# A chain of attention and two expert layers: TensorE forms the low parts of the turned w3, GpSimd takes more of the splits and products

**Trace summary.** The page is one execution under the profiler, slowest core; times in us unless marked ns, Lnnn a source line. Parts: engine busy times, 40 slices in busy tenths (PEclk is TensorE's granted clock), DMA queues, the critical chain, the costliest instruction groups (busy, mean ns, idle before and its releaser), DMA issues.

```text
span 946.5 us, 19770 instructions
## 1 busy us (share of the span) xinstructions
PE 891.6 (94%) x8468; PEld 759.0 (80%) x8468; DVE 481.2 (51%) x754; ACT 398.8 (42%) x724; POOL 53.0 (6%) x54
## 2 busy tenths in 40 slices
PE   5776978899999999999999999999999999999998
PEld 5775866677887887788878888888888888888887
DVE  3869644885579458845965444353222222213122
ACT  2433365535553764457455545563222222222221
POOL 1002100110012001100110000000000000000000
PEclk8878887989999999999999999999999999999999
DMA  9836075106210630171021002403020202010101
GB/s 198 202 89 184 27 184 74 34 2 94 66 35 3 111 81 2 21 138 36 2 41 52 2 2 89 178 1 100 0 67 1 67 1 67 1 34 1 34 0 34
DMA packets 75367, 55.78 MB, mean 59 GB/s; under 512 B 55056, under 2 KB 63760, under 8 KB 74768
## 3 DMA queue, kind: packets, MB, share of 16 engines
q1 hardware_dynamic: 73808, 50.85, 22.7%
q10 hardware_dynamic: 1472, 3.67, 1.6%
HBM read 41.81 MB, written 12.68 MB: 58 GB/s over the span
## 4 chain that ended last, share of the span: by engine, by line
PE 67%; DVE 9%; issue 3%; ACT 1%; DVEq 0%
PE bank L1456 11%; PE bank L1455 11%; PE bank L1454 10%; PE bank L1188 10%; PE bank L1190 10%; PE bank L1189 10%; PE bank L1122 2%; DVE leaf_scores L932 2%; PE bank L1104 1%; DVE gated L1036 1%; DVE y_rows L1025 1%; DVE state L1014 1%; DVE g_lo L521 1%; DVE products L464 1%; PE bank L1156 1%
## 5 line engine op out<-in xcount | busy, mean ns | idle before, releaser
L1424 DVE TENSOR_TENSOR product<-bank,a_copy 128x512 f32<-128x512 f32 x48 | 33.2, 692 | 221.8 <-PE bank L1456 221.8
L1188 PE MATMUL bank<-x_hi,w_in_hi 128*128 128x512 f32 x288 | 117.3, 407 | 1.8 <-DVE x_lo L1030 1.6
L1188 PE MATMUL bank<-g_hi,w_out_hi 128*128 128x512 f32 x288 | 118.0, 410 | 0.0
L1190 PE MATMUL bank<-g_hi,w_out_lo 128*128 128x512 f32 x288 | 113.8, 395 | 0.0
L1189 PE MATMUL bank<-g_lo,w_out_hi 128*128 128x512 f32 x288 | 113.7, 395 | 0.0
L1190 PE MATMUL bank<-x_hi,w_in_lo 128*128 128x512 f32 x288 | 113.5, 394 | 0.0
L1189 PE MATMUL bank<-x_lo,w_in_hi 128*128 128x512 f32 x288 | 113.5, 394 | 0.0
L1456 PE MATMUL bank<-y_hi,w_lo 128*128 128x512 f32 x288 | 112.7, 391 | 0.0
L1455 PE MATMUL bank<-y_lo,w_hi 128*128 128x512 f32 x288 | 112.7, 391 | 0.0
L1454 PE MATMUL bank<-y_hi,w_hi 128*128 128x512 f32 x288 | 112.0, 389 | 0.0
L811 ACT ACTIVATE g_hi<-gated 128x512 fp32r<-128x512 f32 x96 | 60.9, 634 | 119.6 <-DVE gated L1036 119.5
(11 more groups left out here) (129 smaller groups left out, 1475.5 us busy)
## 6 DMA issues: line engine op xcount, KB each, us to landing
v_rows<-in_v_dram SPq DMA_DIRECT2D x96, 48.0 KB, 2.3
middle<-middle_out SPq DMA_DIRECT2D x6, 768.0 KB, 3.7
f_raw<-in_f_logit_dram SPq DMA_DIRECT2D x44, 96.0 KB, 3.6
kq_raw<-in_k_dram SPq DMA_DIRECT2D x40, 96.0 KB, 5.0
kq_raw<-in_q_dram SPq DMA_DIRECT2D x40, 96.0 KB, 3.2
out_dram<-out_rows SPq DMA_DIRECT2D x10, 384.0 KB, 4.1
w_in_raw<-in_moe_w_in_dram SPq DMA_DIRECT2D x3, 1024.0 KB, 6.9
w_out_raw<-in_moe_w_out_dram SPq DMA_DIRECT2D x4, 768.0 KB, 7.9
```

Of the source, the lines that this page charges most:

```text
L1188: nc.tensor.matmul(o, w[0], b[0], start=first, stop=False)
L1190: return nc.tensor.matmul(o, w[1], b[0], start=False, stop=last_)
L1424: nc.vector.tensor_tensor(pf[:, f % RING], b_bank[f % 2][:, 0:GROUP], af[:, f % 2], ALU.mult)\
```

**Old kernel.**

| what | value |
|---|---|
| time, median of 3 runs | 947.86 us (947.73 to 949.67) |
| time of the profiled execution | 948.23 us |
| its span | 946.5 us |
| TensorE matmuls busy (PE) | 891.6 us, 94% |
| VectorE busy (DVE) | 481.2 us, 51% |
| ScalarE busy (ACT) | 398.8 us, 42% |
| GpSimd busy (POOL) | 53.0 us, 6% |
| mean granted TensorE clock | 0.969 |

**Reference program.**

```python
def _attn_ref(q, k, v, f_logit):            # (4, 8, 768, 48) each
    f = 1.0 / (1.0 + np.exp(-f_logit))
    for t in range(S):
        state = f[:, :, t, :, None] * state + np.einsum('bhd,bhe->bhde', k[:, :, t], v[:, :, t])
        y[:, :, t] = np.einsum('bhd,bhde->bhe', q[:, :, t], state)

x = attn_out.transpose(0, 2, 1, 3).reshape(B * S, H * D)      # (3072, 384)
h = x @ w_in                                                  # (384, 2048)
g = np.where(h >= 1, h, np.where(h <= -1, 0.0, (h + 1) ** 2 / 4))
x = g @ w_out                                                 # (2048, 384)
h = (x @ w1) * (x @ w2) @ w3                                  # (384, 1024) twice, (1024, 1024)
out = h @ w_last                                              # (1024, 384)
```

**Change tried.** TensorE gets a matrix of minus one on the diagonal. For each half of a block of w3 it still turns four tiles into a PSUM bank, and ScalarE copies them out as the high part. Then TensorE writes the bank anew: minus the high part (one matmul over 512 columns), plus the same four tiles turned once more by plain matmuls against the identity, added in PSUM. ScalarE copies the result out as the low part, where VectorE made it by a subtraction; the next load of w3's rows is issued after that. Among the low parts of the gated rows, GpSimd takes five of sixteen in a round (one before); it takes seven of fourteen low parts of the weights (none before) and two of four of the last weight (none before). Of the nine leaf products of a unit it takes one in unit 0 (none before), four in unit 1 (two before) and six in every other (one before). The tables of places are new.

```diff
--- before.py
+++ after.py
@@ -104,6 +104,7 @@
         gt = place("gated", [P, GATED, UNIT])
         g = [place(f"g_{n}", [P, RING, UNIT], F32R) for n in ("hi", "lo")]
         ident = place("ident", [P, P])
+        minus = place("minus_ident", [P, P], F32R)
         masks = place("masks", [P, HALF], I32)
         place("masks_rest", [P, P - HALF], I32)
 
@@ -200,6 +201,7 @@
                 "y_first_in"))
         wl_lo = [ctx.enter_context(nc.semaphore(f"w_last_lo_{n}")) for n in ("gpsimd", "vector")]
         joined_out = ctx.enter_context(nc.semaphore("joined_out"))
+        low_left = ctx.enter_context(nc.semaphore("low_left"))
         given["first"].update(second)
         y_first_hi = ctx.enter_context(nc.semaphore("y_first_hi"))
         y_first_lo = ctx.enter_context(nc.semaphore("y_first_lo"))
@@ -244,20 +246,20 @@
         main_steps += [(kind, n) for n in range(LEVELS) for kind in ("q_next", "k_next")]
 
         MAIN_AT = {
-            None: (29, 29, 29, 30, -5, -4, -3, -3, -4, -2, -2, -1, -1, 3, 6, 9, 13, 14, 17, 18, 15, 20, 17, 18, 22, 24, 3, 3, 6, 6, 9, 9),
-            0: (51, 51, 53, 54, 15, 15, 16, 18, 16, 19, 20, 22, 22, 24, 27, 31, 35, 36, 39, 41, 38, 44, 41, 43, 46, 50, 24, 24, 27, 27, 31, 31),
-            1: (28, 29, 30, 31, 4, 4, 4, 4, 1, 6, 6, 6, 6, 8, 8, 14, 17, 18, 20, 21, 18, 23, 21, 22, 25, 26, 8, 8, 11, 13, 14, 15),
+            None: (29, 30, 30, 31, -4, -1, 0, 1, -4, -1, -1, -1, 0, 4, 7, 9, 11, 14, 17, 18, 15, 20, 17, 18, 22, 26, 6, 6, 7, 7, 9, 9),
+            0: (51, 52, 54, 54, 16, 19, 19, 22, 21, 25, 25, 25, 25, 25, 28, 32, 36, 37, 39, 41, 40, 46, 42, 44, 48, 53, 28, 28, 31, 31, 32, 32),
+            1: (28, 29, 29, 31, 3, 3, 6, 6, 0, 4, 5, 5, 6, 8, 8, 15, 17, 19, 20, 22, 19, 23, 20, 21, 25, 26, 8, 8, 8, 13, 15, 15),
         }
         LEAF_AT = {
-            None: (8, 8, 14, 14, 14, 16, 18, 18, 21, 21, 23, 23, 15, 15, 16, 19, 19, 22, 22, 24, 24, 17, 20, 25),
-            0: (4, 2, 7, 18, 18, 7, 8, 9, 15, 18, 18, 18, 18, 21, 21, 21, 21, 21, 21, 23, 23, 7, 9, 10),
-            1: (24, 27, 32, 31, 31, 32, 35, 35, 37, 37, 40, 40, 31, 32, 32, 35, 35, 39, 39, 41, 42, 33, 35, 43),
+            None: (8, 8, 14, 14, 14, 15, 18, 18, 21, 21, 21, 23, 14, 16, 17, 19, 20, 22, 23, 24, 27, 17, 20, 26),
+            0: (1, 0, 5, 21, 21, 5, 6, 6, 11, 15, 16, 16, 23, 24, 24, 24, 24, 24, 24, 24, 24, 5, 8, 10),
+            1: (27, 28, 32, 33, 34, 34, 37, 37, 40, 40, 41, 41, 32, 34, 34, 37, 38, 40, 41, 42, 46, 36, 38, 53),
         }
-        ON_VECTOR = {None: (0, 1, 2, 3, 4, 5, 6, 8,), 0: (0, 1, 2, 3, 4, 5, 6, 7, 8,), 1: (0, 1, 2, 3, 4, 6, 7,)}
-        LAST_ON_VECTOR, GPSIMD_LOWS, GPSIMD_PIECES = (0, 1, 2, 3,), (6,), ()
-        LAST_AT = 15
-        JOIN_AT = (10, 16, 18, 19, 22, 23, 20, 23, 23, 24, 24, 25, 29, 31, 32, 32, 28, 32, 33, 33, 34, 32, 36, 38, 39, 40, 36, 40, 42, 42, 43, 44, 44, 45, 45, 46, 46, 46, 47, 47)
-        PIECE_AT = (45, 45, 50, 58, 60, 63, 63, 65, 67, 67, 67, 73, 77, 86)
+        ON_VECTOR = {None: (1, 2, 6,), 0: (0, 1, 2, 3, 4, 5, 6, 7,), 1: (1, 4, 5, 6, 7,)}
+        LAST_ON_VECTOR, GPSIMD_LOWS, GPSIMD_PIECES = (0, 2,), (2, 6, 7, 8, 10,), (1, 2, 3, 7, 10, 11, 12,)
+        LAST_AT = 16
+        JOIN_AT = (10, 12, 15, 16, 16, 16, 22, 22, 19, 22, 22, 24, 24, 26, 25, 26, 29, 29, 30, 31, 28, 34, 32, 32, 34, 34, 34, 36, 34, 34, 38, 39, 38, 40, 40, 40, 40, 40, 41, 43, 44, 45, 47, 47, 47, 47, 47, 47)
+        PIECE_AT = (42, 46, 49, 55, 57, 58, 58, 58, 58, 63, 63, 75, 83, 87)
         main_places = sorted((ROUND * (u - 1) + at if u else FIRST + at, n, u)
                              for u in range(UNITS) for n, at in enumerate(MAIN_AT.get(u, MAIN_AT[None])))
 
@@ -318,9 +320,9 @@
 
             return [(leaf_steps[n], u) for at, n, u in leaf_places if at // 1 == pos]
 
-        join_steps = [("turn", 0)]
+        join_steps = [("turn", 0), ("rest", 0)]
         for t in range(T2):
-            join_steps += [("turn", t + 1)] * (t + 1 < T2) + [("join", t, part) for part in range(JOIN_PARTS)]
+            join_steps += [("turn", t + 1), ("rest", t + 1)] * (t + 1 < T2) + [("join", t, part) for part in range(JOIN_PARTS)]
 
         def joins_at(pos):
 
@@ -776,7 +778,7 @@
                         if later(u):
                             wait(act, "h_mm", u - 1, T1)
                         else:
-                            act.wait_ge(turned, 2 * T2)
+                            act.wait_ge(low_left, 2 * T2)
                         nc.scalar.activation(x[0][:, :, n * P:(n + 1) * P], bank[:, 0:DM].rearrange("p (k t) -> p k t", k=KD),
                                              ACT.Copy).then_inc(sems["x_hi"], 1)
 
@@ -841,6 +843,11 @@
                     if t >= 2:
                         act.wait_ge(joined, t - 1)
                     nc.scalar.activation(turned_rows(0, t, half), h_bank[half][:], ACT.Copy).then_inc(turned_hi, 1)
+
+            def turned_low(t):
+                for half in range(2):
+                    act.wait_ge(low_left, 2 * t + half + 1)
+                    nc.scalar.activation(turned_rows(1, t, half), h_bank[half][:], ACT.Copy).then_inc(turned_lo, 1)
                 if t + 4 < T2:
 
                     act.dma_start(w3s[:, t % 4], w3[(t + 4) * P:(t + 5) * P, :]).then_inc(w3_in[t % 4], 16)
@@ -855,6 +862,8 @@
                 for step in joins_at(pos):
                     if step[0] == "turn":
                         turned_high(step[1])
+                    elif step[0] == "rest":
+                        turned_low(step[1])
                     elif step[2] == JOIN_PARTS - 1:
                         joined_copy(step[1])
                 for n in pieces_at(pos):
@@ -880,6 +889,8 @@
             load_leaf(act, 0, f_logit, f_raw, "f_in", (1,))
             load_leaf(act, 0, k, first_k, "k_in", (1,))
             load_leaf(act, 0, q, first_q, "q_in", (1,))
+            act.wait_ge(constants, 3)
+            nc.scalar.activation(minus[:], ident[:], ACT.Copy, scale=-1.0).then_inc(turned_hi, 1)
             for pos in range(FIRST, ROUND * UNITS):
 
                 if pos >= 0 and pos % 2 == 0:
@@ -1040,18 +1051,9 @@
                 if i not in GPSIMD_LOWS:
                     low_part(dve, nc.vector, i, u)
 
-            def turned_low(t):
-                for half in range(2):
-                    dve.wait_ge(turned_hi, 2 * t + half + 1)
-                    nc.vector.tensor_tensor(turned_rows(1, t, half), h_bank[half][:],
-                                            turned_rows(0, t, half).bitcast(F32), ALU.subtract).then_inc(turned_lo, 1)
-
             def weights(pos):
                 if pos == FIRST + LAST_AT:
                     low_last(dve, nc.vector, True)
-                for step in joins_at(pos):
-                    if step[0] == "turn":
-                        turned_low(step[1])
                 for n in pieces_at(pos):
                     if n not in GPSIMD_PIECES:
                         low_weights(dve, nc.vector, n)
@@ -1202,6 +1204,17 @@
                                                    ident[:])
                     last.then_inc(turned, 1)
 
+            def rest_of(t):
+
+                for half in range(2):
+                    pe.wait_ge(turned_hi, 2 * t + half + 2)
+                    nc.tensor.matmul(h_bank[half][:], minus[:], turned_rows(0, t, half), start=True, stop=False)
+                    for j in range(T2 // 2):
+                        kk = half * T2 // 2 + j
+                        last = nc.tensor.matmul(h_bank[half][:, j * P:(j + 1) * P], w3s[:, t % 4, kk * P:(kk + 1) * P], ident[:],
+                                                start=False, stop=j == T2 // 2 - 1)
+                    last.then_inc(low_left, 1)
+
             def join(t, part):
 
                 if t == 0:
@@ -1244,7 +1257,7 @@
 
             def weights(pos):
                 for step in joins_at(pos):
-                    (turn if step[0] == "turn" else join)(*step[1:])
+                    {"turn": turn, "rest": rest_of, "join": join}[step[0]](*step[1:])
 
             def turn_of_units(u):
 
```

**Outcome.** New time over old: 0.9932, so faster.

The kernel after takes 941.38 us (median of 13 runs, 938.92 to 946.9) against 947.73 us (median of 13 runs, 944.34 to 949.67) for the kernel before in the same sessions: the ratio is 0.9932, with a 95% interval of 0.9915 to 0.9948, so 6.3 us less. The profiled execution after took 941.97 us, its span is 940.2 us, and the mean granted clock is 0.983.

The account below looks back on a forecast made before the run. TensorE was taken to bound the kernel from 200 us on. Before that, 1 to 3 us lost up to 123 us and 4 to 6 us back by 200 us gave about 3 us won: 944.8 us, range 937 to 954.

Parts of the forecast that it names:

- relief of VectorE in the first round: From 123 to 200 us: VectorE loses some 13 us of work, and 4 to 6 us were expected back.
- from 200 us on TensorE bounds the kernel: From 200 us on: TensorE is busy 736.8 of 746.5 us at full clock, so more GpSimd work wins little.
- the second turning costs TensorE 24 us: In the join of w3: sixteen sets of four plain fp32 matmuls and one over 512 columns add 24 us to TensorE.
- the part ahead of the round loses 1 to 3 us: From 28 to 123 us: 24 us more TensorE work against 18.3 us idle, partly given back by clock; 1 to 3 us lost.
- the fall to the other side: First 123 us: TensorE waits for ScalarE's copies, 24 us fall on unit 0's chain; about 954 us; slower given 0.33.

**Why the prediction was right in its range and sign, and where its reason failed.**

The forecast was 944.8 us, in a range of 937 to 954 us, and the kernel took 941.4 us, 0.9932 of before, 6.3 us less. The time lies close to it, but its main term was wrong: the 3 us forecast were relief of VectorE in the first round, less what the second turning costs ahead of it. That the sum came out on the right side is in part luck.

The main cause of the gain is the new places of unit 1's attention in the first round of the expert layer. With this one table row put into the kernel before, and nothing else, it took 940.55 us, 0.9930 of before (0.9911 to 0.9949); the whole change gives 0.9932. That it is this row that carries the gain in the kernel after too is read from traces, since that kernel was not run with the old row: every kernel with the new row spends 107 to 110 us between the round's first matmul on low rows and the first store copy of unit 0 (115 us with the old one). In the old order TensorE reached the first state update of unit 1 at 185.6 us and waited 4.9 us for ScalarE's copy of the k rows. That copy stood in ScalarE's order behind another that had to wait for VectorE's gating of the hidden values, and VectorE had a low part, a product and a sum of the next unit in front of that. Then TensorE ran at 1.2 GHz until about 195.5 us. With the update and the turning ahead of it one place later alone, the wait was 2.8 us and the kernel took 0.9971 of before. The whole row also removes a wait of 2.6 us for k_cols, which this smaller edit leaves, and adds 2.1 us for the state. How the rest of its gain divides over its places was not tried.

Step by step:

- That from 200 us on TensorE bounds the kernel and little is at stake there: right. GpSimd took five times the low parts in each round, and from the first store copy of unit 0 (6.3 us earlier) to the end of the span it took 709.3 us in both kernels.
- That the second turning costs TensorE 24 us: right in size, 25.5 us in the trace (17.5 for the plain turnings, 8.0 for the matmuls with minus one).
- That the part ahead of the round loses 1 to 3 us, the rest being hidden in TensorE's idle time and in the clock: right as a net, the first expert round starts 1.9 us later, and the clock from 28 to 123 us rose from 0.86 to 0.96. The net hides two large terms that the prediction did not see. The new places of the join, of unit 0 and of the splits alone cost 8.4 us ahead of the round (the kernel with the places alone took 1.0032 of before), with TensorE waiting 11.3 us for VectorE's subtractions (3.1 us before). The second turning and GpSimd's shares together win 6.5 us of it back. With the new places and the shares but the subtraction on VectorE, TensorE waited 18.4 us for it and the kernel took 0.9999 of before; with the new places and the turning but the old shares it took 0.9982. Only both together reach 0.9932.
- That unloading VectorE gives 4 to 6 us back in the first round: this step failed. The stretch gave 8.2 us (about 1.3 us of them work moved behind its end), but not for that reason. With GpSimd's shares alone, in the old order, the kernel was slower, 1.0036 of before, the wait for the k rows was still 4.3 us, and the stretch still took 115.5 us; with all new places and no relief of VectorE at all it took 107.5 us. VectorE was busy while TensorE waited, but what counted was which instruction stood in front of which. The prediction read the load of the engines and passed over the table rows of unit 1, which it could have held against the wait of 4.9 us.
- That the fall to the other side would come from the turnings in TensorE's order: it did not. TensorE waited 1.5 us in all for ScalarE's copies of the high parts before it formed the low ones.

So the turning on TensorE and the larger share of GpSimd, which name the change, pay only for what its other new places cost: with all the new places, and neither of the two, the kernel took 1.0032 of before, with both 0.9932. Against the old kernel with unit 1's row alone, the whole rest is worth about nothing: 0.9932 with it, 0.9930 without, the latter from four runs. Whether either helps by itself in the old order of the join is known for the shares (slower by 0.36%; where in the kernel was not settled, the profiled execution being its shortest at 947.66 us) and was not tried for the turning.

The Trainium skill, page "TensorE: Matmul & The Clock Gate", section "What's actually happening", says that the array runs at 1.2 GHz unless recent activity releases the gate to 2.4 GHz. The traces agree: after 4.9 us of idle the matmuls of 512 columns started 0.43 us apart instead of 0.23 us, and the clock from 190 to 200 us was 0.72. A wait of 2.8 us was followed by either: the clock of the same 10 us was 1.00 in the kernel with unit 1's places alone and 0.83 in the one with two steps moved.

**What to carry to other kernels.**

Where engines run in order and one of them is nearly full, look first at each wait of the full engine, and at what its queue could do ahead of the waiting instruction. Moving two steps by one place gave 0.3% and one row of places 0.7%, as much as the whole rebuilding of this change, in which 10.3 us of VectorE's work became 25.5 us of TensorE's. When a change brings work and order together, run the order alone: a new order can cost in one stretch just what it wins in the next.

**What the runs showed of the hardware.**

VectorE and GpSimd can hold each other up when both take two operands from SBUF (the on-chip memory that the engines work in). In the kernel after, GpSimd's low parts took longer, and VectorE's as well. The groups of the whole span, from the page after:

```profile
L523 POOL TENSOR_TENSOR g_lo<-gated,g_hi 128x512 fp32r<-128x512 f32 x30 | 46.3, 1545 | 303.6 <-ACT g_hi L813 303.6
...
L523 DVE TENSOR_TENSOR g_lo<-gated,g_hi 128x512 fp32r<-128x512 f32 x66 | 52.7, 798 | 43.0 <-ACT g_hi L813 42.9
```

GpSimd's mean was 1545 ns, where it was 1330 ns for the six before, and VectorE's 798 ns against 688 ns. These means hide few long ones among many that are unchanged: GpSimd's median is 1292 ns (1291 before) and its longest 4198 ns, VectorE's median 692 ns (691 before) and its longest 1533 ns (695 before). The timeline of the kernel after shows the sharpest case on GpSimd:

```profile
172.19 1.22 DVE L992 TENSOR_TENSOR k_cols<-k_cols,total 112x1024 f32<-112x1024 f32 x1
172.88 4.20 POOL L523 TENSOR_TENSOR g_lo<-gated,g_hi 128x512 fp32r<-128x512 f32 x1 [2.80 <-ACT g_hi L813]
173.32 1.75 DVE L932 TENSOR_TENSOR q_leaf<-kq_raw,f_raw 128x1536 f32<-128x1536 f32 x1
174.99 0.95 DVE L453 TENSOR_TENSOR products<-kq_raw,k_leaf 128x768 f32<-128x768 f32 x1
```

One low part took GpSimd 4.20 us while VectorE had three operations of this kind behind each other; VectorE's took what they take alone. The other way round, of VectorE's three splits of 1024 columns in the kernel after (1945 ns on average, where six took 1222 ns each before) two took their usual time and one did not. The tile's view has shortest/median/longest, the timelines the two engines' parts:

```profile
L398 DVE TENSOR_TENSOR w_in_lo<-w_in_raw,w_in_hi x3: 1211/1216/3409, 103.8 to 130.0; 128x1024 fp32r<-128x1024 f32 x3
...
126.59 2.41 POOL L398 TENSOR_TENSOR w_in_lo<-w_in_raw,w_in_hi 128x1024 fp32r<-128x1024 f32 x1 [1.53 <-ACT w_in_hi L822]
126.67 4.54 DVE L398 TENSOR_TENSOR w_in_lo<-w_in_raw,w_in_hi 128x1024 fp32r<-128x1024 f32 x2
```

GpSimd's split started 0.08 us ahead of VectorE's and ran for its usual 2.41 us, and VectorE's took 3.41 us, its usual 1.22 us and 2.2 us more. The Trainium skill, page "SBUF — State Buffer", section "SBUF: two separate sides", says why: the two engines take a shared pair of ports under an exclusive lock, for a whole instruction, when VectorE has two SBUF inputs and GpSimd's instruction reads SBUF. The traces agree: in both cases the engine that was at work first kept its times, and the other's instruction was longer by about the time until the first was through. So a subtraction that moves to GpSimd is not all taken off VectorE.
